# A fused attention and two-MLP kernel on one core: the first token unit's first MLP is cut into two tiles of 256 columns, and the second half of its attention levels moves into the first of them

## The chip, the cores and the metric

The kernel runs on one core of a Trainium2 chip. The metric is the device time in microseconds (us) of the whole program. The engines are named as in the profile: PE (TensorE, matmul), PEld (TensorE's weight loads), DVE (VectorE), ACT (ScalarE), POOL (GpSimd) and SP (SyncE, whose queue issues the DMAs).

## The reference

Three computations follow one another. A gated linear attention (4 batches, 8 heads, 768 tokens, head size 48) gives x. The first MLP has 2048 hidden columns and a clipped-square activation, the second has 1536 and a SiLU gate.

```python
f = 1.0 / (1.0 + np.exp(-f_logit))
for t in range(S):
    state = f[:, :, t, :, None] * state + einsum('bhd,bhe->bhde', k[:, :, t], v[:, :, t])
    y[:, :, t] = einsum('bhd,bhde->bhe', q[:, :, t], state)
x = y.transpose(0, 2, 1, 3).reshape(3072, 384)
h = x @ moe_w_in
g = where(h >= 1, h, where(h <= -1, 0, (h + 1) ** 2 / 4))
x = g @ moe_w_out
a = x @ moe2_w_gate
out = (a * sigmoid(a) * (x @ moe2_w_val)) @ moe2_w_out
```

## The kernel before

The 768 tokens are cut into six units of 128 tokens. With four batches a unit is a tile of 512 columns of x (`UT`), which are 16 pairs of batch and head pair (`BP`).

**Attention of a unit.** The gates are multiplied up a binary tree: levels m = 1, 2, 4, ... 64 combine the left and right blocks of 2m tokens. Each level has a step for each half of the batches (`g` = 0, 1; step `s` = 2 x level + g). A step is: ACT copies the right halves of the queries into `right_q` (`copy_right`, L681, two instructions), PE makes 32 small matmuls into one of three PSUM banks (`level`, L407), DVE takes the wanted entries of the first four levels into `scores` with a mask (`take_level`, L967, two instructions), DVE scales the queries (`scale_q`, L948), POOL scales the keys (`scale_k`, L1117) and multiplies the gates of the two blocks (`merge`, L1124). Level 16's result is taken by ACT (`take_blocks`, L693). Level 32 is `whole` (L420, taken at L705) and level 64 is `last_level` (L433, taken at L713, or at L723 in the first unit). Before the next level can run, its query copy needs `scale_q` of the level before, its matmuls need `scale_k` of the level before, and the scaling of level l needs the gates merged at level l-1. `outputs` then makes y for each batch (L463, L468, L474, L478), ACT and DVE split it in two fp32r parts (`split_y`, L747 and L993), and the state is carried on through `turn_keys` (L492) and `key_values` (L504). In units 2 to 5 ACT writes the diagonal into `scores` (`place_diag`, L662); in units 0 and 1 DVE makes `own_values` instead (L930) from `diag` (L911 or POOL's L1101, L917), and PE adds them in `outputs`.

**First MLP of a unit.** All its matrix products are three fp32r matmuls (hi x hi, lo x hi, hi x lo). A tile has 16 chunks. Chunk c is `hidden` (9 matmuls, L554 to L556), `clamp` on DVE (L1031), `square` on ACT (L800), `activate` on DVE (L1038), `split_g1` on ACT (L807) and on POOL (L1152), and, `LAG` = 2 chunks later, `project1` (9 matmuls, L568 to L570). `hidden(c)` waits for `activate(c-2)`, since there are two `hid` banks. The second MLP follows for the six units, with no attention beside it.

**Order.** Each engine has its own instruction stream in order, and each is written out by places. A tile has 32 places (`HS`), two for each chunk. While tile m's MLP runs, the places hold the attention of unit m+1 (place h), the tail of unit m (place h+32) and the lead of unit m+2 (place h-32, down to -13). The namedtuple `Plan` says at which place each step of a unit stands on every engine. `FIRST` is unit 0's plan: it runs ahead of all MLP work, with the two halves of the batches in alternation. `SECOND` is unit 1's, `USUAL` that of the others. Within a place each engine's stream has the attention steps and then, in fixed slots, its share of the MLP chunk. Splitting the weights of the first MLP also stands in these streams: ACT makes the hi parts (L786, L790), POOL the lo parts of w_in (L1139), DVE those of w_out (L1018). `keep_warm` (L511) makes matmuls whose results nobody reads, during unit 0's steps. SP's queue issues the loads of each unit in order, each behind a wait for the buffer.

Of the kernel before, what the change touches and what calls it, by code (L numbers as in the profile page):

```python
# [13 lines left out]
P = 128  # L14
# [32 lines left out]

WHOLE0 = STEPS
# [21 lines left out]
FIRST = Plan(own=(), diag=(18, 20), own_v=(21, 22), place=(), sigmoid=(-6, -5), gated=(-6, -4),  # L70
             copy=(-6, -4, 1, 3, 5, 7, 9, 11, 13, 15, 17, 19), step=(0, 2, 4, 6, 8, 10, 12, 14, 16, 18),
             take=(2, 4, 6, 8, 10, 12, 14, 16), block_take=(20, 21), scale=(-5, 2, 3, 5, 7, 9, 11, 13, 15, 17, 19, 19),
             turn=(0, 2, 4, 6, 8, 10, 12, 14, 16, 18, 20, 20, 22, 22), whole=20, whole_take=22, last=22, last_take=23,
             decay=24, y=(24, 24, 24, 24), y_out=(24, 24, 25, 25), tk=HS, tk_out=(HS, HS, HS),
             kv=HS + 2, state=HS + 3, state_place=HS + 5)


def usual(levels, whole, last, y, **others):
# [6 lines left out]
             turn=[h + g for h in levels + (whole, last) for g in range(2)], whole=whole, whole_take=whole + 1,  # L85
             last=last, last_take=last + 1, decay=y + 1, y=(y, y, y, y), y_out=(y, y, y + 1, y + 1),
# [4 lines left out]
SECOND = usual((6, 9, 12, 14, 16), 18, 21, 23, own=(9, 11), diag=(17, 18), own_v=(19, 20), place=(), sigmoid=(-2, -1),  # L91
               gated=(-1, 1))
# [4 lines left out]
W2_EARLY = 5  # L97
W2_SLOTS = (8, 10, 12)
# [11 lines left out]
def turns(m, h):  # L110

    now = [(m, h + HS)] if m >= 0 else []
    if m + 1 < UNITS:
        now.append((m + 1, h))
    if m + 2 < UNITS and h - HS >= H_FIRST:
        now.append((m + 2, h - HS))
    return now


def fill(a, i):  # L120

    return a * FILLS + i
# [7 lines left out]
def merges(a, s):  # L130

    return sum(SCALES if 0 < b < UNITS - 1 else SCALES - 2 for b in range(a)) + s


def build(nc, f, q, k, qt, kt, v, w_in, w_out, w_gate, w_val, w2_out, masks, ident, x1, out):
# [46 lines left out]
    values = att("values", [P, BP, P])  # L182
    q_tok = att("q_tok", [P, B * DM])
# [8 lines left out]
    keys_tok = [at(n, o, [P, BP * 2 * D + R - D]) for n, o in (("keys_tok0", X + 2 * KC * UT * 4), ("keys_tok", A))]  # L192
# [26 lines left out]
    half_took = sem("half_took")  # L219
# [37 lines left out]

# [3 lines left out]
    def chunk2(u, c):  # L261
        return UNITS * FC1 + u * FC2 + c

    @block.sync
    def _(sp):
        def load_f(a, gs=(0, 1)):
            if a == 1:
                sp.wait_ge(filled, fill(0, Y0))
                sp.wait_ge(k_scaled, SCALES)
                sp.wait_ge(g_merged, merges(0, COPIES))  # L270
            elif a > 1:
                sp.wait_ge(filled, fill(a, 0))
# [36 lines left out]
        def store(u):  # L309
            sp.wait_ge(acc_took, (UNITS + u + 1) * KC)  # L310
# [949 lines left out]
```

## Time and profile before

| | us |
|---|---|
| median of 3 runs | 1028.82 (1027.88 to 1028.92) |
| the profiled execution's own time | 1029.0 |
| its span, first to last instruction | 1027.2 |
| mean granted TensorE clock | 0.995 of full speed |
| PE busy in the span | 994.6 (97%) |
| DVE, ACT, POOL busy | 489.2, 466.1, 427.3 |

The span is read as a row of stages: unit 0's attention alone, the first MLP's six tiles with the attention of the later units beside them, then the second MLP. The time of a stage is set by the engine whose wait ends last in it. PE's busy time uses modelled ends that overlap for matmuls in a row, so a matmul's pace is read from the distance of the starts.

### The profile page before, as it was taken

Reading aid. Unit: us, or ns where it says so; the run is one execution under the profiler, and the core shown is the slowest. Engines: PE = TensorE matmul, PEld = TensorE weight load, DVE = VectorE, ACT = ScalarE, POOL = GpSimd, SP = SyncE. Lnnn points to the kernel's source line nnn. Section 1 sums busy time; section 2 is a strip of 40 time slices with the busy share of each in tenths; the row PEclk is TensorE's granted clock in tenths of the full one; section 3 lists DMA queues with packets and bytes.
Section 4 is the critical chain, followed back from the end, with each engine's and each line's share of the span. In section 5 each row is a group of like instructions: output and inputs, shape, how many; then the busy total and the mean of one; then the engine's idle time right before and its main releaser. Section 6 shows DMA issues by size and latency. Waiting matters only on the chain.

```text
span 1027.2 us, 19928 instructions
## 1 busy us (share of the span) xinstructions
PE 994.6 (97%) x8277; PEld 828.3 (81%) x8277; DVE 489.2 (48%) x615; ACT 466.1 (45%) x851; POOL 427.3 (42%) x360
## 2 busy tenths in 40 slices
PE   4789999999999999999999999999999999999998
PEld 4668688888888888888888888888888888888886
DVE  7879948745954874584355422222222222232221
ACT  5865667657667765766355322221222222221221
POOL 6759736652763665385265222222222222222222
PEclk9999999999999999999999999999999999999999
DMA  9540133015005201300541010010100100000000
GB/s 353 197 157 2 63 108 151 1 45 184 32 3 173 86 2 51 116 32 2 185 139 47 1 62 1 10 53 1 58 4 1 62 1 1 32 0 1 31 1 32
DMA packets 17802, 63.61 MB, mean 62 GB/s; under 512 B 1968, under 2 KB 2352, under 8 KB 16944
## 3 DMA queue, kind: packets, MB, share of 16 engines
q1 hardware_dynamic: 17712, 62.33, 16.8%
q8 instruction: 66, 1.08, 0.4%
q14 instruction: 24, 0.20, 0.1%
HBM read 52.89 MB, written 9.44 MB: 61 GB/s over the span
## 4 chain that ended last, share of the span: by engine, by line
PE 89%; POOL 4%; issue 2%; DVE 2%; ACT 1%; DMA 1%; SPq 0%; ACTq 0%; POOLq 0%; DVEq 0%
PE acc L568 11%; PE acc L569 10%; PE acc L570 10%; PE bank L595 7%; PE bank L594 7%; PE bank L596 7%; PE hid L554 6%; PE hid L556 6%; PE hid L555 6%; PE bank L407 4%; PE hid L595 2%; PE hid L594 2%; PE hid L596 2%; POOL keys L1117 2%; PE bank L474 2%
## 5 line engine op out<-in xcount | busy, mean ns | idle before, releaser
L1159 POOL TENSOR_TENSOR g_lo<-prod,g_hi 128x512 fp32r<-128x512 f32 x72 | 93.1, 1293 | 347.7 <-ACT g_hi L846 347.7
L1152 POOL TENSOR_TENSOR g_lo<-act_tmp,g_hi 128x512 fp32r<-128x512 f32 x96 | 127.3, 1326 | 166.2 <-ACT g_hi L807 166.2
L1050 DVE TENSOR_TENSOR sig<-sig,bank 128x512 f32<-128x512 f32 x72 | 49.5, 688 | 275.4 <-ACT sig L840 275.4
L846 ACT CAST g_hi<-prod 128x512 fp32r<-128x512 f32 x72 | 44.7, 621 | 248.1 <-PE acc L570 248.1
L1117 POOL TENSOR_TENSOR keys<-keys,gates 128x512 f32<-128x512 f32 x82 | 107.9, 1317 | 73.3 <-PE bank L407 48.3
L554 PE MATMUL hid<-x_hi,win_hi 128*128 128x512 f32 (+1 forms) x291 | 117.0, 402 | 2.8 <-DVE act_tmp L1038 2.4
L568 PE MATMUL acc<-g_hi,wout_hi 128*128 128x512 f32 x288 | 114.2, 397 | 1.2 <-POOL g_lo L1152 1.2
L556 PE MATMUL hid<-x_hi,win_lo 128*128 128x512 f32 (+1 forms) x291 | 113.7, 391 | 0.0
L555 PE MATMUL hid<-x_lo,win_hi 128*128 128x512 f32 (+1 forms) x291 | 113.4, 390 | 0.0
L569 PE MATMUL acc<-g_lo,wout_hi 128*128 128x512 f32 x288 | 112.3, 390 | 0.0
L570 PE MATMUL acc<-g_hi,wout_lo 128*128 128x512 f32 x288 | 112.2, 390 | 0.0
L681 ACT COPY right_q<-queries 64x512 f32<-64x512 f32 x144 | 91.0, 632 | 37.3 <-PE bank L407 20.0
L967 DVE COPY_PREDICATED scores<-mask,bank 64x512 f32<-64x512 int32 x96 | 98.9, 1030 | 7.5 <-PE bank L407 6.2
L1031 DVE TENSOR_SCALAR act_tmp<-hid 128x512 f32<-128x512 f32 x96 | 65.9, 687 | 68.9 <-PE hid L556 68.9
L807 ACT CAST g_hi<-act_tmp 128x512 fp32r<-128x512 f32 x96 | 59.5, 619 | 79.9 <-DVE act_tmp L1038 79.6
L1038 DVE TENSOR_TENSOR act_tmp<-hid,act_tmp 128x512 f32<-128x512 f32 x96 | 66.0, 688 | 51.5 <-ACT act_tmp L800 50.8
L594 PE MATMUL bank<-x_hi,wg_hi 128*128 128x512 f32 x216 | 84.0, 389 | 0.0
L595 PE MATMUL bank<-x_lo,wg_hi 128*128 128x512 f32 x216 | 84.0, 389 | 0.0
L596 PE MATMUL bank<-x_hi,wg_lo 128*128 128x512 f32 x216 | 84.0, 389 | 0.0
L840 ACT ACTIVATE sig<-bank 128x512 f32<-128x512 f32 x72 | 43.1, 598 | 89.9 <-PE bank L596 89.9
L407 PEld LDWEIGHTS bank<-right_q,keys 128*64 128x64 f32 x1920 | 61.9, 143 | 26.8 <-issue 18.9
L568 PE MATMUL acc<-g_hi,wo_hi 128*128 128x512 f32 x213 | 82.9, 389 | 0.0
(102 smaller groups left out, 1932.9 us busy)
## 6 DMA issues: line engine op xcount, KB each, us to landing
gates<-in_f_dram SPq DMA_DIRECT2D x12, 512.0 KB, 5.1
queries<-in_q_dram SPq DMA_DIRECT2D x12, 512.0 KB, 4.9
keys<-in_k_dram SPq DMA_DIRECT2D x12, 512.0 KB, 4.7
values<-in_v_tok_dram SPq DMA_DIRECT2D x6, 1024.0 KB, 7.5
q_tok<-in_q_tok_dram SPq DMA_DIRECT2D x12, 384.0 KB, 7.7
k_tok<-in_k_tok_dram SPq DMA_DIRECT2D x12, 384.0 KB, 8.2
x_dram<-x_out SPq DMA_DIRECT2D x6, 768.0 KB, 3.3
x_raw<-x_dram SPq DMA_DIRECT2D x6, 768.0 KB, 5.5
```

Of the source, the lines that this page charges most:

```text
L407: last = pe.matmul(of(a, s)[rows(half), x * R:(x + 1) * R], keys[:, bp, half * HALF:(half + 1) * HALF], right_q[:, bp, half].rearrange("p ...
L554: pe.matmul(o, hi, x_hi[m % 2][:, kc, t], start=(kc == 0), stop=False)
L555: pe.matmul(o, hi, x_lo[m % 2][:, kc, t], start=False, stop=False)
L556: last = pe.matmul(o, lo, x_hi[m % 2][:, kc, t], start=False, stop=(kc == KC - 1))
L568: pe.matmul(o, hi, g_hi[:, c % RING], start=first, stop=False)
L569: pe.matmul(o, hi, g_lo[:, c % RING], start=False, stop=False)
L570: last = pe.matmul(o, lo, g_hi[:, c % RING], start=False, stop=last_chunk)
L594: pe.matmul(o[c % 2][:, :], hi, x_hi[u % 2][:, kc], start=(kc == 0), stop=False)
L595: pe.matmul(o[c % 2][:, :], hi, x_lo[u % 2][:, kc], start=False, stop=False)
L596: last = pe.matmul(o[c % 2][:, :], lo, x_hi[u % 2][:, kc], start=False, stop=(kc == KC - 1))
L1117: pool.tensor_tensor(kl, kl, right.broadcast_to([P, BP // 2 * P // (2 * m), m]), ALU.mult).then_inc(k_scaled, 1)
L1152: pool.tensor_tensor(g_lo[:, c % RING, :], act_tmp[:, 2 + c % 2, :], g_hi[:, c % RING, :].bitcast(F32), ALU.subtract).then_inc(g_lo_done, 1)
```

## The change

Unit 0's columns go through the first MLP as two tiles of 256 columns (batches 0 and 1, then batches 2 and 3), so there are seven tiles (`TILES`) in place of six. Tile 0 has no attention of unit 1's levels beside it but the second half's levels of unit 0; tile 1 has unit 1. `FIRST` is written anew: the first half's steps stand at places -30 to -11 ahead of all MLP work, its outputs at -9; the second half's first level at -8, its next four at 1, 4, 7 and 10, `whole` at 13, `last` at 16, its outputs at 19, the keys' turn at 22 and the state at 25 to 28, all in tile 0. Bank order, semaphore counts and the take of `whole` and `last` are by half for unit 0. Unit 1's plan begins earlier in its tile. The weights' splits are spread over other places: three of w_in's eight lo parts and four of its hi parts stand ahead of tile 0 with one hi part of w_out; the rest, and all eight lo parts of w_out, stand in tile 0. The loads of the first half come first in SP's queue.

```diff
+PER_HALF = NL + 3
+FIRST_TK0 = 2 * PER_HALF
+TILES = UNITS + 1
...
-FIRST = Plan(own=(), diag=(18, 20), own_v=(21, 22), place=(), sigmoid=(-6, -5), gated=(-6, -4),
-             copy=(-6, -4, 1, 3, 5, 7, 9, 11, 13, 15, 17, 19), step=(0, 2, 4, 6, 8, 10, 12, 14, 16, 18),
-             take=(2, 4, 6, 8, 10, 12, 14, 16), block_take=(20, 21), scale=(-5, 2, 3, 5, 7, 9, 11, 13, 15, 17, 19, 19),
-             turn=(0, 2, 4, 6, 8, 10, 12, 14, 16, 18, 20, 20, 22, 22), whole=20, whole_take=22, last=22, last_take=23,
-             decay=24, y=(24, 24, 24, 24), y_out=(24, 24, 25, 25), tk=HS, tk_out=(HS, HS, HS),
-             kv=HS + 2, state=HS + 3, state_place=HS + 5)
+FIRST = Plan(own=(), diag=(-14, 11), own_v=(-13, 14), place=(), sigmoid=(-32, -20), gated=(-32, -12),
+             copy=by_half((-31, -28, -25, -22, -19, -16), (-9, -5, 2, 5, 8, 11)),
+             step=by_half((-30, -27, -24, -21, -18), (-8, 1, 4, 7, 10)),
+             take=by_half((-29, -26, -23, -20), (-6, 2, 5, 8)), block_take=(-15, 11),
+             scale=by_half((-31, -28, -25, -22, -19, -16), (-8, 1, 4, 7, 10, 13)),
+             turn=by_half((-30, -27, -24, -21, -18, -15, -11), (-7, 1, 4, 7, 10, 13, 17)),
+             whole=(-15, 13), whole_take=(-12, 14), last=(-12, 16), last_take=(-10, 17),
+             decay=HS, y=(-9, -9, 19, 19), y_out=(-9, -9, 19, 20), tk=22, tk_out=(23, 23, 24),
+             kv=25, state=26, state_place=28)
...
-SECOND = usual((6, 9, 12, 14, 16), 18, 21, 23, own=(9, 11), diag=(17, 18), own_v=(19, 20), place=(), sigmoid=(-2, -1),
-               gated=(-1, 1))
+SECOND = usual((0, 3, 6, 9, 12), 15, 18, 21, own=(-7, -6), diag=(-3, -2), own_v=(13, 14), place=(), sigmoid=(-8, -7),
+               gated=(-6, -5))
...
-W2_EARLY = 5
-W2_SLOTS = (8, 10, 12)
+W1_HI = ((-21, -18, -14, -11), (0, 2, 4, 6))
+W1_LO = ((-14, -10, -6), (3, 5, 7, 9, 11))
+W2_HI = ((-6,), (1, 3, 5, 7, 9, 11, 13))
+W2_LO = ((), (0, 2, 4, 6, 8, 10, 12, 14))
...
+def columns(m):
+    return slice(0, UT) if m > 1 else slice(m * UT // 2, (m + 1) * UT // 2)
...
-            dve.tensor_scalar(act_tmp[:, c % 2, :], hid[c % 2][:, :], 1.0, -1.0, ALU.min, ALU.max).then_inc(clamped, 1)
+            t = columns(m)
+            dve.tensor_scalar(act_tmp[:, c % 2, t], hid[c % 2][:, t], 1.0, -1.0, ALU.min, ALU.max).then_inc(clamped, 1)
...
-                if a == 0 and s >= WARM_FROM:
+                if a == 0 and h < 0 and s % 2 == 0 and s >= WARM_FROM:
                     keep_warm(WARM)
...
-        for m in range(UNITS):
+        for m in range(TILES):
             for c in range(FC1):
                 hidden(m, c)
```

## Rows read from the trace of the kernel before

**Rows 1.** Windows, five stages: PE, PEld, DVE, ACT, POOL busy, clock, DMA.

```profile
0.00:57.10 57.10, 34.55 (x741) 31.73 (x742) 40.32 (x43) 37.19 (x62) 42.69 (x37) 0.94 0.76 281
57.10:76.00 18.90, 16.07 (x133) 13.50 (x134) 17.42 (x17) 12.66 (x20) 9.51 (x6) 0.91 0.35 113
76.00:129.00 53.00, 50.26 (x603) 39.64 (x602) 49.19 (x54) 31.66 (x56) 43.40 (x37) 1.00 0.09 31
129.00:159.00 30.00, 29.62 (x474) 26.00 (x474) 14.12 (x20) 20.24 (x52) 9.98 (x9) 1.00 0.45 159
159.00:250.00 91.00, 91.00 (x1048) 75.96 (x1047) 58.41 (x76) 60.43 (x121) 49.93 (x46) 1.00 0.24 86
```

**Rows 2.** PE's timeline in unit 0's attention: start, duration, line, [idle before].

```profile
8.67 1.98 PE L407 MATMUL bank<-right_q,keys 128*64 128x64 f32 x32 [8.67 <-ACT right_q L681]
...
39.87 1.10 PE L420 MATMUL bank<-right_q,keys 128*32 128x64 f32 x64 [2.04 <-ACT right_q L681]
...
48.67 0.86 PE L463 MATMUL bank<-eye,own_values 128*32 128x128 f32 x24
...
50.22 0.84 PE L463 MATMUL bank<-eye,own_values 128*32 128x128 f32 x24
```

**Rows 3.** DVE's timeline: a scaling, then masked copies of two levels of unit 1.

```profile
28.86 0.69 DVE L948 TENSOR_TENSOR queries<-queries,gates 128x512 f32<-128x512 f32 x1
...
77.58 5.41 DVE L967 COPY_PREDICATED scores<-mask,bank 64x512 f32<-64x512 int32 x4 [0.23 <-PE bank L407]
...
97.99 2.96 DVE L967 COPY_PREDICATED scores<-mask,bank 64x512 f32<-64x512 int32 x4
```

**Rows 4.** PE's timeline beside tile 0: a level, and tile 1's first matmul.

```profile
76.38 2.09 PE L407 MATMUL bank<-right_q,keys 128*64 128x64 f32 x64
...
158.93 0.39 PE L554 MATMUL hid<-x_hi,win_hi 128*128 128x512 f32 x1
```

**Rows 5.** ACT's timeline ahead of tile 0: a query copy and a weight split.

```profile
36.31 1.25 ACT L681 COPY right_q<-queries 64x512 f32<-64x512 f32 x2
...
49.06 0.83 ACT L790 CAST wout_hi<-wout_raw 128x768 fp32r<-128x768 f32 x1
```

**Rows 6.** Window with the takes of block, whole and last: length, ACT busy, clock.

```profile
39.75:49.07 9.32, 8.18 (x22) 0.82 0.38 122
```

**Rows 7.** DVE's groups by form in the window 57 to 140: busy, mean ns.

```profile
L948 DVE TENSOR_TENSOR queries<-queries,gates 128x512 f32<-128x512 f32 x14 | 16.7, 1215 | 1.9 <-POOL gates L1124 1.0 <-PE bank L433 0.6 <-ACT right_q L681 0.2
L1018 DVE TENSOR_TENSOR wout_lo<-wout_raw,wout_hi 128x768 fp32r<-128x768 f32 x7 | 9.9, 1432 | 0.0
L1031 DVE TENSOR_SCALAR act_tmp<-hid 128x512 f32<-128x512 f32 x12 | 8.2, 679 | 0.5 <-PE hid L556 0.5
L993 DVE TENSOR_TENSOR x_lo<-bank,x_hi 128x384 fp32r<-128x384 f32 x5 | 2.8, 557 | 9.0 <-ACT x_hi L747 9.0
```

**Rows 8.** PE's timeline, hidden: narrow (256 columns), then wide (512).

```profile
57.31 0.28 PE L555 MATMUL hid<-x_lo,win_hi 128*128 128x256 f32 x1
...
58.02 0.28 PE L555 MATMUL hid<-x_lo,win_hi 128*128 128x256 f32 x1
...
74.25 0.39 PE L554 MATMUL hid<-x_hi,win_hi 128*128 128x512 f32 x1
...
74.93 0.39 PE L554 MATMUL hid<-x_hi,win_hi 128*128 128x512 f32 x1
```

**Rows 9.** PE's timeline where its pace falls.

```profile
68.46 0.47 PE L554 MATMUL hid<-x_hi,win_hi 128*128 128x512 f32 x1 [2.17 <-DVE act_tmp L1038]
...
69.41 0.63 PE L554 MATMUL hid<-x_hi,win_hi 128*128 128x512 f32 x1
69.84 0.63 PE L555 MATMUL hid<-x_lo,win_hi 128*128 128x512 f32 x1
```

**Rows 10.** ACT's timeline, one of unit 2's four diagonals beside tile 0's end.

```profile
149.31 2.46 ACT L662 ACTIVATE scores<-eye,diag 128x128 f32<-128x128 f32 x8
```

**Rows 11.** POOL's timeline: eight lo parts of w_in in a row.

```profile
48.23 15.80 POOL L1139 TENSOR_TENSOR win_lo<-win_raw,win_hi 128x768 fp32r<-128x768 f32 x8
```

More of the change, by code:

```diff
@@ L182, in build @@
     values = att("values", [P, BP, P])
+    tok = place
     q_tok = att("q_tok", [P, B * DM])
@@ L317, in store_last, with load_first @@
                 sp.dma_start(out[UNITS - 1][:, dm], result[:, dm, :]).then_inc(stored, 16)
-        for g in range(2):
+        def load_first(g):
             load_f(0, (g,))
@@ L406, in level @@
                 for half in range(2):
-                    last = pe.matmul(of(a, s)[rows(half), x * R:(x + 1) * R],
+                    last = pe.matmul(t[rows(half), x * R:(x + 1) * R],
                                      keys[:, bp, half * HALF:(half + 1) * HALF],
@@ L503, in key_values @@
                     k = (2 * bp + e) * D
-                    last = pe.matmul(of(a, i)[rows(e), x * D:(x + 1) * D], keys_tok[min(a, 1)][:, k:k + R],
+                    last = pe.matmul(bank[kv_fill(a, g) % 3][rows(e), x * D:(x + 1) * D], keys_tok[min(a, 1)][:, k:k + R],
                                      values[:, bp, d:d + D], start=True, stop=True)
@@ L517, in attention @@
                     pe.wait_ge(const_in, 16)
-                if a == 0 and s >= WARM_FROM:
+                if a == 0 and h < 0 and s % 2 == 0 and s >= WARM_FROM:
                     keep_warm(WARM)
-            if h == PLANS[a].whole:
-                whole(a)
-                if a == 0:
+            for g in placed(PLANS[a].whole, h):
+                whole(a, g)
+                if a == 0 and g == 0:
                     keep_warm(WARM)
-            if h == PLANS[a].last:
-                last_level(a)
-                if a == 0:
+            for g in placed(PLANS[a].last, h):
+                last_level(a, g)
+                if a == 0 and g == 0:
                     keep_warm(WARM_LAST)
@@ L566, in project @@
                 hi, lo = (t[:, c % 2, dm * P:(dm + 1) * P] for t in w[c // 2][0:2])
-                o = acc[dm][:, :]
-                pe.matmul(o, hi, g_hi[:, c % RING], start=first, stop=False)
-                pe.matmul(o, hi, g_lo[:, c % RING], start=False, stop=False)
-                last = pe.matmul(o, lo, g_hi[:, c % RING], start=False, stop=last_chunk)
+                o = acc[dm][:, t]
+                pe.matmul(o, hi, g_hi[:, c % RING, t], start=first, stop=False)
+                pe.matmul(o, hi, g_lo[:, c % RING, t], start=False, stop=False)
+                last = pe.matmul(o, lo, g_hi[:, c % RING, t], start=False, stop=last_chunk)
             last.then_inc(out_done, 1)
@@ L1084, in _ @@
                         split_wb(2, c - 10)
-        activate(UNITS - 1, FC1 - 1)
+        activate(TILES - 1, FC1 - 1)
         for u in range(UNITS):
```

435 lines of the change are left out of this document (236 added, 199 removed).

## The prediction

> **What bounds the kernel now.** I read the windows by stage first, then the timelines of PE, DVE, ACT and POOL in the first 160 us, then the groups. From 159 us on PE has no idle time beside attention [rows 1], so nothing that the change does there can pay or cost: all that it can win lies ahead. In the first 57.1 us PE is busy for only 34.55 us [rows 1], a good part of that with matmuls that keep it warm. That stage begins with the first level at 8.67 and ends with four outputs from 48.67 on [rows 2]: ten level steps, whole, last, outputs. DVE is its engine with the least rest (40.32 us, though it has little in the first and the last ten), since each step of the first two levels takes two masked copies of 1.35 us, and of the next two levels two of 0.74 [rows 3].
>
> The second thing to see is what comes behind. From 76 to 129 us unit 1's levels run beside the wide tile 0: DVE is busy for 49.19 of 53 us and POOL for 43.40, and yet PE loses only 53 - 50.26 = 2.7 us [rows 1]. This stage stands just at balance: wide chunks cover the levels, with nothing to spare. The change takes PE work out from beside this DVE work.
>
> **The change part by part**
>
> **1. The prologue gets short.** Only the first half's chain stands ahead of tile 0. A level goes: scale queries 0.7 [rows 3], copy 1.25 [rows 5], 32 matmuls 2.09 / 2 = 1.05 [rows 4], and masked copies (2.7 in the first two) stand in between, so 3.4 us a level. From 8.67 [rows 2] five levels bring whole to 25.7. After the last query copy ACT has half of the takes' 8.2 us [rows 6] and two weight splits of 0.83 [rows 5], 5.8 us, so outputs can start near 31.6. Two outputs at 50.22 - 48.67 = 1.55 each [rows 2] and the split of the second, 0.56 on DVE [rows 7] behind about as much on ACT, end at 35.9. DVE's order (diag, own values, gating of the second half) ends about there too. I take 37 for the first MLP matmul, with 35 (no gaps) and 42 (4.4 us a level: masked copies, and scaling and merging that hinder each other) as bounds. Against 57.1 that is **-20.1**.
>
> **2. PE work that moves behind it.** Four level steps at 1.05 to 1.15, half of whole (0.55, [rows 2]), half of last, which I take at 0.7, and two outputs at 1.55: **+8.9**. It was PE work before too, but where PE was waiting. The second half's first level stays ahead. Turning the keys and the state's matmuls cost the same in either place. The warm matmuls left out lay in the prologue's waits and count nothing.
>
> **3. Narrow matmuls.** Six distances from 57.31 to 58.02 give 0.118 us for 256 columns, three from 74.25 to 74.93 give 0.227 for 512 [rows 8]. Two tiles of 288 narrow ones for 288 wide: 576 x 0.118 - 288 x 0.227 = **+2.6**. The Trainium skill ("TensorE: Matmul & The Clock Gate", Back-to-back issue gap) gives a warm gap of N / 2.4 + 2.5 ns; by it the doubling would cost 0.7 us. The rows show the larger floor, and they decide.
>
> **4. Old waits that go.** From 57.1 to 159 PE was idle for 2.8 + 2.7 + 0.4 = 5.9 us [rows 1], and nine matmuls behind the 2.17 us wait went at 0.43 in place of 0.227 [rows 9], 1.9 more. The new order overlays all this: **-7.8**.
>
> Without a new wait that makes -16.4. The question is how much comes back.
>
> **5. New waits in tile 0.** A chunk now gives PE only 18 x 0.118 = 2.1 us, and hidden(c) waits for activate(c-2), which stands in DVE's queue behind attention steps. DVE's chunk work shrinks less. No row has 256 columns; 0.557 for 384 and 0.679 for 512 [rows 7] give an estimate of 0.43, so 0.86 a chunk. Beside it, in chunks 0 and 1, DVE has the masked copies of the half's first level (2.7, at place -6), a scaling 1.2, a w_out split 1.4 [rows 7] and masked copies 2.7. So activate(0) ends some 8.4 us after the tile begins, where PE comes to it at 3.3: 5 us lost. In chunks 2 to 7 DVE has four scalings (4.8), three w_out splits (4.2), masked copies 3.0, diag and own values some 3.5, and 6 x 0.86, together 20.7; PE has 12.7 of MLP, two levels and whole, and some 1.2 more, 16.8. That is 4 more, of which I take 3 (own values fit behind). At places 26 and 27 unit 1's gating and two state additions stand against a PE chunk of 2.1: 1.5. Together **+9.5**; from 4 (all scalings at 0.69, DVE a chunk ahead) to 14.
>
> **6. New waits in tile 1.** Unit 1 has a level (both halves) every three places, that is one and a half chunks: PE 3.2 + 2.1 = 5.3 us. DVE needs for the first and second level 5.4 of masked copies, 2.4 of scaling and 1.3 of MLP, 9.1; for the next two 3.0 + 2.4 + 1.3 = 6.7; for the fifth 3.7 [rows 3, 7]. Five levels: 35.3 against 26.5, and own values (2) follow. DVE can go in ahead by about a chunk: **+8**, from 3 to 12. Beside the wide tile the same three places gave PE 6.1 + 2.1 = 8.2 us, which is why it just held before.
>
> **7. ACT at the end of tile 1.** Unit 2's four diagonals, 2.46 us each [rows 10], stand in places 25 to 28. Before, two wide chunks and the state's matmuls covered them; now PE has some 9 us in chunks 12 to 14 for what takes ACT 13.5 with squares, splits and key copies, and ACT has no lead, since it waited for the outputs just before. **+3**, from 0 to 5.
>
> **8. Clock.** PE fell to the lower of its two levels, 1.2 GHz, behind the waits before 69 us, which cost 1.9 us [rows 9]; from 76 on the granted clock was 1.00 through 2.7 us of shorter waits [rows 1]. For waits of 3 to 5 us in chunk 1 and in tile 1 I count **+1**, from 0 to 6: a slow stretch inside a stage that DVE bounds is mostly hidden.
>
> **9. Costs nothing.** POOL's five lo parts of w_in, 2 us each [rows 11], stand in tile 0 three chunks ahead of their use; with halved g_lo parts POOL's sum stays below DVE's. If they came late, hidden(6) and later would wait. Unit 1's gates are loaded behind the second half's last level, place 17, and read at place 24, with outputs and key turns between, over 10 us; if late, unit 1's gating is. The store of tile 0 stands in SP's queue ahead of unit 2's tokens, which are needed 17 places later. From tile 2 on the order is the old one.
>
> **The sum.** -16.4 + 9.5 + 8 + 3 + 1 = +5.1. The profiled execution took 1029.0 for a span of 1027.2 and the median of the runs is 1028.8: 1034.1 by the one, 1033.9 by the other. I say **1033.9**.
>
> **Rivals**
>
> **A. DVE's order absorbs the load: faster.** Steps 5 to 8 come to under 14.4 in place of 21.5. For it: beside the wide tile DVE was over 90% busy and PE lost 2.7 us [rows 1], and a scaling takes 0.69 where nothing hinders it [rows 3]. Against: there PE's work in three places was as long as DVE's, now it is 1.4 to 3.8 us shorter for each level. With waits of 11 in all it is -5.4, 1023.4; with 8, 1020.4. Chance 0.26.
>
> **B. Gain and waits cancel.** Waits of 14.4 to 18.4 put it within 2 us: 1029. Chance 0.17.
>
> **C. The clock decides: slower by much.** Place: chunks 1 to 7 of tile 0 and 0 to 6 of tile 1, where PE waits for DVE in each chunk. Price: a narrow chunk at 1.2 GHz takes 4.2 in place of 2.1 us; four such chunks that DVE's queue doesn't cover are 8.5 us, so 1042. It decides from where the low level outlasts the chunk with the wait. Against: the clock stayed at 1.00 through the short waits from 76 to 129 [rows 1]. The same page of the Trainium skill (HAM oscillation) tells of a kernel whose thin bursts of matmuls with idle gaps fell back to the half clock each time; by that rule this rival would be the likely one, while the trace shows it only once behind the prologue. Chance 0.08.
>
> **D. The prologue isn't short.** If the half's chain waits for the second half's loads, the first weights or a slow clock (the first level took 1.98 us, [rows 2]) and MLP starts at 42, the sum is +10, 1039. Chance 0.12.
>
> **How the numbers follow.** My own case (waits of 18.4 to 28) has 0.37 and lies at 1031 to 1040. With C and D, slower by over 0.2% (2 us, about what a measurement of this kernel can tell from no change) has 0.57, within it 0.17, faster 0.26. The range takes in B, D and most of A: 1021 to 1042.
>
> **What would show it.** Right: first MLP matmul at 35 to 40; PE idle for 8 to 12 us in each narrow tile, mostly at hidden and waiting for DVE's activation; DVE over 90% busy in the first half of each; the first matmul of tile 2 at 160 to 166, where tile 1's was at 158.93 [rows 4]. Wrong: PE busy over 95% through tiles 0 and 1, tile 2 beginning before 157, or a first MLP matmul after 42.

## The result, and the profile after

| | before | after |
|---|---|---|
| median, runs on the same chip | 1028.35 us (4 runs) | 1047.99 us (4 runs: 1046.56 to 1049.14) |
| profiled execution, span | 1027.2 | 1047.4 |
| first MLP matmul | 57.1 | 38.50 |
| first matmul of the wide tile behind it (after: tile 2, before: tile 1) | 158.93 | 178.75 |
| from the one to the other | 101.8 | 140.25 |
| behind it | 868.3 | 868.65 |

The change makes the kernel slower: ratio 1.0187, 95% interval 1.0173 to 1.0201. The forecast was slower as well, but by 5.1 us; it became 19.6 by the medians and 20.2 in the span, outside the range of 1021 to 1042. I use the span in what follows.

PE's waits over the whole run show the place of the loss. Their rows are: engine, what it computes, line <- releaser: us in total, times, longest.

```profile
PE hid L641 <- DVE act_tmp L1116: 13.4, 7, 6.2
PE bank L490 <- ACT right_q L768: 8.5, 1, 8.5
PE acc L655 <- POOL g_lo L1229: 7.5, 10, 1.7
PE bank L490 <- POOL keys L1193: 4.1, 3, 1.7
```

The 8.5 us are the program's start, and 3.4 of the 4.1 for POOL's keys lie in the prologue. The others lie in the two narrow tiles: `hidden` waits for `activate`, `project1` for POOL's `g_lo`, a level for POOL's keys. From tile 2 on both kernels take the same time within 0.4 us, as the table's last row says. That is a balance: tile 1's last two chunks of `project1` fall there and are narrow (2.0 us less than two wide ones), and tile 2's first chunk runs at the lower clock (3.84 us in place of 2.04). So the loss is in the 140.25 us between the first MLP matmul and tile 2. The windows of after by stage, with the columns of [rows 1]:

```profile
0.00:38.50 38.50, 23.37 (x412) 21.44 (x413) 24.65 (x25) 21.76 (x37) 21.89 (x22) 0.96 0.84 320
38.50:49.00 10.50, 3.72 (x50) 3.27 (x50) 10.38 (x10) 3.97 (x8) 7.81 (x5) 0.86 0.00 0
49.00:74.50 25.50, 20.25 (x237) 18.56 (x237) 19.19 (x28) 15.57 (x33) 18.26 (x16) 0.92 0.01 2
74.50:102.40 27.90, 25.98 (x369) 24.87 (x370) 17.48 (x29) 17.47 (x37) 19.45 (x14) 1.00 0.61 209
102.40:139.00 36.60, 32.18 (x531) 29.96 (x529) 35.34 (x49) 22.47 (x48) 28.64 (x28) 0.95 0.17 56
139.00:178.70 39.70, 34.14 (x612) 32.14 (x609) 15.67 (x29) 25.98 (x70) 16.61 (x19) 0.96 0.30 108
```

Beside each stage I set the PE work that it holds, added up as the prediction does (chunks at 2 x 9 x 0.118 us, attention steps at their own durations): 3.4, 16.8, 25.4, 28.4 and 31.1 us for the last five (estimates to some 0.3 us each). What a stage is longer than that is its loss (chunk 2 begins at 49.08, so the first stage counts 10.6 and the second 25.4):

| stage | DVE busy | lost | forecast |
|---|---|---|---|
| tile 0, chunks 0 and 1 | 99% | 7.2 | 5 |
| tile 0, chunks 2 to 7 | 75% | 8.6 | 3 |
| tile 0, rest | 63% | 2.5 | 1.5 |
| tile 1 to 139 | 97% | 8.2 | 8 |
| tile 1 from 139 | 39% | 8.6 | 3, and 1 for the clock |

The losses are 35.1 us together, the forecast of steps 5 to 8 was 21.5. Two rows stand out: in chunks 2 to 7 and in tile 1's second half most of the loss came where DVE was busy for only 75% and 39%: there it isn't the throughput of DVE that binds.

PE's timeline at the places that matter (start, duration, what, idle before):

```profile
38.50 0.36 PE L641 MATMUL hid<-x_hi,win_hi 128*128 128x256 f32 x1 [0.21 <-DVE x_lo L1069]
...
49.08 0.55 PE L641 MATMUL hid<-x_hi,win_hi 128*128 128x256 f32 x1 [6.18 <-DVE act_tmp L1116]
49.43 0.41 PE L642 MATMUL hid<-x_lo,win_hi 128*128 128x256 f32 x1
49.64 0.41 PE L643 MATMUL hid<-x_hi,win_lo 128*128 128x256 f32 x1
...
61.38 0.28 PE L641 MATMUL hid<-x_hi,win_hi 128*128 128x256 f32 x1
62.34 0.28 PE L643 MATMUL hid<-x_hi,win_lo 128*128 128x256 f32 x1
...
176.69 0.55 PE L655 MATMUL acc<-g_hi,wout_hi 128*128 128x256 f32 x1 [1.74 <-POOL g_lo L1229]
178.75 0.63 PE L641 MATMUL hid<-x_hi,win_hi 128*128 128x512 f32 x1
179.18 0.63 PE L642 MATMUL hid<-x_lo,win_hi 128*128 128x512 f32 x1
```

`hidden(2)` waits 6.18 us. Behind that wait narrow matmuls start 0.21 apart (49.43 to 49.64), at 1.2 GHz (the granted clock is 0.50 from 47 to 52); at 61.38 eight distances take 0.96 us, 0.120 each. Tile 2 too begins at 1.2 GHz, 0.43 apart, as [rows 9] did.

What DVE and POOL did in the 6.18 us, in their timelines:

```profile
38.87 2.69 DVE L1043 COPY_PREDICATED scores<-mask,bank 64x512 f32<-64x512 int32 x2
41.59 0.42 DVE L1108 TENSOR_SCALAR act_tmp<-hid 128x256 f32<-128x256 f32 x1
42.05 1.75 DVE L1024 TENSOR_TENSOR queries<-queries,gates 128x512 f32<-128x512 f32 x1
43.72 2.24 DVE L1094 TENSOR_TENSOR wout_lo<-wout_raw,wout_hi 128x768 fp32r<-128x768 f32 x1
45.88 2.59 DVE L1043 COPY_PREDICATED scores<-mask,bank 64x512 f32<-64x512 int32 x2
48.51 0.42 DVE L1116 TENSOR_TENSOR act_tmp<-hid,act_tmp 128x256 f32<-128x256 f32 x1
```

```profile
41.42 1.83 POOL L1215 TENSOR_TENSOR win_lo<-win_raw,win_hi 128x768 fp32r<-128x768 f32 x1
43.21 1.94 POOL L1193 TENSOR_TENSOR keys<-keys,gates 128x512 f32<-128x512 f32 x1
```

The order is the one that step 5 gave, but two terms are longer: the scaling takes 1.75 (0.69 where it is free, [rows 3]) and the split 2.24 (0.95 for the same one at 85.39). Both end about 0.6 and 0.8 us behind the POOL instruction that runs beside them (43.25, 45.15). The clamp and the activation of a 256-column chunk take 0.42, as estimated, and the masked copies in front take 2.69 and 2.59.

In chunks 4 to 6 the delay passes from engine to engine. POOL's timeline, then ACT's:

```profile
64.14 1.56 POOL L1193 TENSOR_TENSOR keys<-keys,gates 128x512 f32<-128x512 f32 x1
65.78 0.90 POOL L1200 TENSOR_TENSOR gates<-gates 128x32 f32<-128x32 f32 x1
66.63 0.72 POOL L1229 TENSOR_TENSOR g_lo<-act_tmp,g_hi 128x256 fp32r<-128x256 f32 x1
```

```profile
65.41 1.25 ACT L768 COPY right_q<-queries 64x512 f32<-64x512 f32 x2
66.68 1.49 ACT L781 COPY scores<-bank 16x256 f32<-16x256 f32 x4
68.19 0.83 ACT L861 CAST wout_hi<-wout_raw 128x768 fp32r<-128x768 f32 x1
68.93 0.41 ACT L871 ACTIVATE act_tmp<-act_tmp 128x256 f32<-128x256 f32 x1
```

A chunk passes clamp (DVE), square (ACT), activate (DVE), hi part (ACT), lo part (POOL). The square at 68.93 stands behind 3.6 us of attention and weight work on ACT, the lo part at 66.63 behind 2.5 us on POOL. PE's longest wait in this stage, 1.70 us ahead of chunk 8, ends with an activation on DVE (73.92) that stands behind 3.9 us of scaling, split and `own_values`. PE's timeline, then DVE's:

```profile
74.48 0.36 PE L641 MATMUL hid<-x_hi,win_hi 128*128 128x256 f32 x1 [1.70 <-DVE act_tmp L1116]
```

```profile
72.06 1.94 DVE L1006 TENSOR_TENSOR own_values<-values,diag 128x384 f32<-128x384 f32 x2
```

Each engine has idle time, none is full, and yet PE waits, since the chunk two later may not begin before this one is through. With wide tiles a chunk gave PE 4.1 us of cover for each such detour, now it gives 2.1.

### The profile page after: what moved, and what is told of

The parts are those of the page before. It is cut to its first block, busy times and chain, and to the rows that moved or that the text cites. A ratio compares the mean times of both kernels' runs of the same rounds, so it can differ in the third digit from the quotient of the medians.

```text
span 1047.4 us, 20626 instructions
## 1 busy us (share of the span) xinstructions
PE 1004.2 (96%) x8532; PEld 848.0 (81%) x8532; DVE 492.7 (47%) x647; ACT 470.2 (45%) x890; POOL 435.6 (42%) x376
## 3 DMA queue, kind: packets, MB, share of 16 engines
q1 hardware_dynamic: 18368, 62.33, 16.8%
## 4 chain that ended last, share of the span: by engine, by line
PE 88%; DVE 4%; issue 3%; POOL 2%; ACT 0%; ACTq 0%; DVEq 0%; POOLq 0%
PE acc L655 11%; PE acc L656 10%; PE acc L657 10%; PE bank L682 7%; PE bank L681 7%; PE bank L683 7%; PE hid L641 6%; PE hid L643 6%; PE hid L642 6%; PE bank L490 4%; PE hid L682 2%; PE hid L681 2%; PE hid L683 2%; PE bank L564 2%; DVE scores L1043 1%
## 5 line engine op out<-in xcount | busy, mean ns | idle before, releaser
L1229 POOL TENSOR_TENSOR g_lo<-act_tmp,g_hi 128x512 fp32r<-128x512 f32 (+1 forms) x112 | 135.8, 1212 | 173.5 <-ACT g_hi L879 168.5
L641 PE MATMUL hid<-x_hi,win_hi 128*128 128x512 f32 (+1 forms) x336 | 126.3, 376 | 13.6 <-DVE act_tmp L1116 13.4
L655 PE MATMUL acc<-g_hi,wout_hi 128*128 128x512 f32 (+1 forms) x336 | 124.3, 370 | 7.5 <-POOL g_lo L1229 7.5
L642 PE MATMUL hid<-x_lo,win_hi 128*128 128x512 f32 (+1 forms) x336 | 121.8, 362 | 0.0
L656 PE MATMUL acc<-g_lo,wout_hi 128*128 128x512 f32 (+1 forms) x336 | 121.0, 360 | 0.0
L657 PE MATMUL acc<-g_hi,wout_lo 128*128 128x512 f32 (+1 forms) x336 | 120.9, 360 | 0.0
L879 ACT CAST g_hi<-act_tmp 128x512 fp32r<-128x512 f32 (+1 forms) x112 | 62.5, 558 | 99.7 <-DVE act_tmp L1116 99.4
L1108 DVE TENSOR_SCALAR act_tmp<-hid 128x512 f32<-128x512 f32 (+1 forms) x112 | 68.2, 609 | 71.8 <-PE hid L643 71.8
L1116 DVE TENSOR_TENSOR act_tmp<-hid,act_tmp 128x512 f32<-128x512 f32 (+1 forms) x112 | 68.4, 611 | 59.0 <-ACT act_tmp L871 58.0
L641 PEld LDWEIGHTS hid<-x_hi,win_hi 128*128 128x128 f32 x336 | 64.3, 192 | 25.7 <-issue 8.7
```

The lines of the kernel that those rows point to most:

```text
L641: pe.matmul(o, hi, x_hi[x][:, kc, t], start=(kc == 0), stop=False)
L642: pe.matmul(o, hi, x_lo[x][:, kc, t], start=False, stop=False)
L655: pe.matmul(o, hi, g_hi[:, c % RING, t], start=first, stop=False)
L656: pe.matmul(o, hi, g_lo[:, c % RING, t], start=False, stop=False)
L657: last = pe.matmul(o, lo, g_hi[:, c % RING, t], start=False, stop=last_chunk)
L1229: pool.tensor_tensor(g_lo[:, c % RING, t], act_tmp[:, 2 + c % 2, t], g_hi[:, c % RING, t].bitcast(F32), ALU.subtract).then_inc(g_lo_done, 1)
```

## The experiments

My theory after the result: in tile 0 the loop's slack of two chunks (two `hid` banks, two `g` slots) is too short in time once a chunk is 2.1 us, and the queues of DVE and POOL are out of step with it; in tile 1 it is DVE's throughput, then ACT's diagonals. Rivals: the clock, bare throughput of DVE in tile 0 too, and the moved half itself rather than the narrow tiles. Thirteen kernels ran. Changes in time are against after's median. The intervals of the ratios leave each change open by some 2 to 3 us, so those of 2 us are hardly clear of noise; lengths of tiles are from one trace of each kernel.

**A third bank and a longer ring.** The three narrow accumulators fit in two banks, so the third can be a third `hid` bank; `g` and its temporaries get four half-width slots, and `project1` runs four chunks behind.

```diff
+def slot(m, c):
+    return slice(0, UT) if m > 1 else slice(c // 2 % 2 * UT // 2, (c // 2 % 2 + 1) * UT // 2)
...
+        return hid[c % 2][:, :] if m > 1 else (*hid, acc[2])[(m * FC1 + c) % 3][:, 0:UT // 2]
...
-            if n >= 2:
-                pe.wait_ge(activated, n - 1)
+            if n >= 3:
+                pe.wait_ge(activated, n - 2 if m < 2 else n - 1)
```

> The changed kernel with more slack in the two narrow tiles: the accumulators of a narrow tile are packed in two PSUM banks, so that a third bank takes hidden chunks, g and the activation's temporaries have four halves, and project runs four chunks behind hidden in place of two. Work of every engine unchanged. If the new waits come from the short loop (hidden waits for the activation two chunks back, project for g_lo two chunks back, while each stands behind attention steps in an in-order queue), PE's idle time between the first MLP matmul (38.5) and tile 2 (178.7), 24 us, falls to 10 to 14 and the time by 10 to 16 us, to 1032 to 1038. If it is the sum of DVE's work beside a tile with half of PE's work (DVE bounds by throughput), slack of one or two chunks gives 2 to 5 us: 1043 to 1046.

1042.28 us, -5.7 (ratio to before 1.0133, interval 1.011 to 1.0155). The clamps of chunks 2 and 8 start at 49.88 and 71.15, 21.3 apart, in place of 51.37 and 76.20, 24.8; PE's work there is 16.8. Tile 1 hardly got shorter (76.8 from its first clamp to tile 2's, 78.0 in after). The waits moved:

```profile
PE bank L508 <- POOL keys L1211: 7.1, 5, 1.7
PE hid L659 <- DVE act_tmp L1134: 4.3, 2, 2.6
```

`hidden`'s waits fell from 13.4 to 4.3, and the levels' for POOL's keys rose from 4.1 to 7.1 (3.4 of each lie in the prologue). So slack was a cause, but 5.7 came of the 10 to 16 that the theory expected, which is nearer to the 2 to 5 of its rival; the four runs differ by 3.7 us (1040.93 to 1044.62). Many of the waits left are at the levels, so their chain seems to stand behind the slack.

The same without the third bank, the longer ring alone:

```diff
-                if c >= LAG:
-                    project1(m, c - LAG)
-                elif m > 0:
-                    project1(m - 1, c - LAG + FC1)
+                while done <= chunk1(m, c) - (4 if m < 2 else LAG):
+                    project1(*divmod(done, FC1))
+                    done += 1
```

> The changed kernel with project four chunks behind hidden in the narrow tiles and four halves for g and the temporaries, but with two banks for hidden as before: the part of the slack experiment that takes away only the waits at project. If those waits (4.9 us in tile 0, 2.6 in tile 1) are a loss of their own, the time falls by 4 to 6 us, as much as the whole slack experiment gave (5.7). If the third bank made that gain, under 2 us: 1046 to 1048, with the waits moved to the hidden matmuls.

1045.87 us, -2.1, where 4 to 6 or under 2 was expected. Of the 5.7 the ring is some 2 and the bank the rest; from clamp 2 to clamp 8 it is 2.1 of 3.5 (22.7 us).

**The half's levels back ahead of tile 0**, tiles still narrow. All steps of the second half run at places -9 to -1.

```diff
-             copy=by_half((-31, -28, -25, -22, -19, -16), (-9, -5, 2, 5, 8, 11)),
-             step=by_half((-30, -27, -24, -21, -18), (-8, 1, 4, 7, 10)),
+             copy=by_half((-31, -28, -25, -22, -19, -16), (-9, -8, -7, -6, -5, -4)),
+             step=by_half((-30, -27, -24, -21, -18), (-8, -7, -6, -5, -4)),
```

> The changed kernel with the second half's levels and outputs of unit 0 put back ahead of all MLP work, behind the first half's; the two narrow tiles, unit 1's plan and the weight splits stay. It undoes the move and leaves the narrow tiles. First MLP matmul at 57 to 62 in place of 38.5. If the levels in tile 0 cost there about what they save ahead, tile 0 (63.9 us) falls to 40 to 46 and the time is 1044 to 1052. If the move is the gain that the sum without new waits says (PE work of 9 us for 20 us of prologue) and the loss is all in tile 1, it is 1054 to 1060.

1052.78 us, +4.8 (1.0236, 1.0212 to 1.0261); the first MLP matmul is at 65.99, later than the 57 to 62 expected. Windows of tile 0 and of tile 1:

```profile
66.00:107.30 41.30, 37.94 (x350) 36.50 (x351) 27.00 (x46) 25.90 (x52) 27.16 (x21) 1.00 0.27 98
107.30:183.40 76.10, 64.52 (x1138) 59.84 (x1137) 50.30 (x77) 47.61 (x116) 44.08 (x47) 1.00 0.24 83
```

This splits the change in two. Moving the half shortens the prologue by 27.5 (65.99 to 38.50; the two halves one behind the other take 66, while before they alternated and took 57.1) and lengthens tile 0 by 22.6 (41.3 to 63.9). Tile 1 takes 76.1 here and 76.4 in after: its loss against some 60 us of PE work has nothing to do with the moved half. It comes of what stands beside the narrow tile 1: unit 1's levels, and at its end unit 2's diagonals.

**The clock.** Matmuls that nobody reads, in unused columns of an accumulator: 16 behind place 3 of tile 0 and 20 in chunks 2, 14 and 15 of tile 1.

```diff
+                fill_in(m, {(0, 1): 16, (1, 2): 8, (1, 14): 4}.get((m, c), 0))
```

> The changed kernel with matmuls whose results nobody reads, at four places where PE waits and its granted clock then falls: 16 ahead of the third hidden chunk of tile 0, and 8, 4 and 8 in chunks 2, 14 and 15 of tile 1. If the lower clock behind these waits is a cause of its own (it holds in some 9 us of PE's work, which makes 4 to 6 us), the time falls by 3 to 6 us, to 1042 to 1045, and the granted clock is 1.00 at 49 to 53 and at 179 to 182. If DVE's queue covers the slow stretches, as I forecast, it stays within 1 us or rises by up to 2.

1046.07 us, -1.9 (1.0165, 1.0149 to 1.0181). The granted clock was whole in all three places:

```profile
38.50:60.00 21.50, 16.58 (x203) 15.60 (x202) 18.59 (x24) 11.73 (x21) 14.18 (x13) 1.00 0.01 2
100.00:120.00 20.00, 19.00 (x292) 17.76 (x290) 19.02 (x23) 9.94 (x21) 15.41 (x14) 1.00 0.30 101
160.00:180.00 20.00, 19.29 (x198) 18.18 (x197) 10.01 (x17) 17.76 (x52) 4.84 (x6) 1.00 0.56 203
```

The stretches at 1.2 GHz hold some 6.7 us of extra PE time in after (49.1 to 53, 117.9 to 121.3, 176.7 to 182.7). Taking them away gives 1.9, between the two expectations: in the rest PE only came earlier to the next wait. In the trace 1.4 of the gain are in the two tiles (138.9 us for 140.25) and 1.9 behind tile 2's start (866.8 for 868.65); that is more than by the medians, since after's profiled run is the slowest of its four. Rival C falls as the main cause.

**The lo parts of the weights.** These two kernels leave a computation out: only 8 of each 384 columns of the lo part of w_out (on DVE), or 8 of each 256 of w_in's (on POOL, five parts), are made, and the matmul uses the hi part in its place.

```diff
+            r = slice(0, 8)
-            dve.tensor_tensor(wout[i][1][:, :, :], wout[i][2][:, :, :], wout[i][0][:, :, :].bitcast(F32), ALU.subtract
+            dve.tensor_tensor(wout[i][1][:, :, r], wout[i][2][:, :, r], wout[i][0][:, :, r].bitcast(F32), ALU.subtract
```

> The changed kernel with DVE's eight lo parts of w_out in tile 0 cut from 768 to 16 columns each, and the matmul that reads them reads the hi part (the product with w_out's lo part is replaced). PE, ACT and POOL have the same work; DVE has some 12 us less in tile 0 (eight of about 1.5). If the first half of tile 0 is bounded by what DVE has to do ahead of each activation, tile 0 (63.9 us from first matmul to tile 1's) falls by 5 to 8 and the time to 1040 to 1043. If DVE had room and the loop's latency through ACT and POOL sets the pace, under 3 us: 1045 to 1048. Tile 1 stays at 76 us.

> The changed kernel with POOL's five lo parts of w_in in tile 0 cut from 768 to 24 columns each, and the hidden matmul that reads the lo part reads the hi part (that product is replaced). POOL has 9 us less in tile 0 (five of 1.84). The forecast costed them at nothing since DVE is the one that bounds. If so, the time stays within 1.5 us. If POOL's order holds g_lo, the scaled keys and the merged gates up, the waits at project in tile 0 (4.9 us) go and the time falls by 3 to 5 us, to 1043 to 1045.

1042.16 us (-5.8) and 1045.26 us (-2.7). The times are as expected (the second 0.3 us above its bound), the traces less so: tile 0 is 3.5 us shorter in the first, between its two expectations, and 1.4 in the second, where `project1`'s waits in tile 0 fell from 4.9 to 3.1 only. POOL's parts, which step 9 costed at nothing, cost some 1.4 to 2.7 us. With both left out:

> Both cuts at once in the changed kernel: DVE's lo parts of w_out to 16 columns and POOL's five lo parts of w_in in tile 0 to 24 (both products with a lo part use the hi part). Singly they gave 5.8 and 2.7 us. If DVE and POOL are bounds one after the other, the gains add: 8.5, 1039.5. If they stand in each other's way (in the trace of e4_w2lo the subtraction of 16 columns at 43.76 still took 1.46 us and ended with POOL's instruction, at 45.2), taking both away frees more than the sum: 10 to 14 us, 1034 to 1038, and DVE's short subtractions take under 0.3 us where POOL is free.

1043.04 us, -5.0, a miss: neither the sum nor more, but no more than w_out's alone. In the trace tile 0 is 3.9 us shorter, for 3.5 and 1.4. That both shorten the same waits is the likely reading. With both and the slack of the first experiment:

> Slack and both cuts at once: the third bank for hidden and four halves (e1_slack), DVE's lo parts of w_out to 16 columns and POOL's five of w_in to 24 (both products use the hi part). From chunk 2 to chunk 8 of tile 0 (clamp to clamp) PE has 16.8 us of work and took 24.8; the slack alone made it 21.3, both cuts 21.8. If queue order and the in-order work of DVE and POOL are the whole loss there, both together bring it to 17 to 19 and the time to 1036 to 1039. If the chain of the second half's levels is a bound of its own (copy, matmuls, scaling and merging, each behind MLP steps in its queue), it stays at 20 to 21.5 and the time at 1040 to 1042.

1039.06 us, -8.9 (1.0097, 1.0082 to 1.0112), 1.8 short of the sum of 5.7 and 5.0. Clamps 2 and 8 start at 49.55 and 68.54, 19.0 apart, in place of 24.8 in after, 21.3 with the slack and 21.8 with both cuts. PE's longest wait there:

```profile
51.33 1.65 PE L508 MATMUL bank<-right_q,keys 128*64 128x64 f32 x32 [2.25 <-DVE scores L1061]
```

Against 16.8 of PE work, 5.8 of the 8 us lost between these clamps are thus placed: 3.5 in the slack and 2.3 in the weights' work on DVE and POOL, or 3.0 in the weights' work and 2.8 in the slack, by which is taken first. Some 2 us are left. The trace shows a level that waits 2.25 us for DVE's masked copies, and a stretch at 1.2 GHz behind it (52.9 to 54.9); how the 2 us divide between them was not tried.

**Unit 1's levels spread over both tiles**: unit 0 complete ahead of tile 0, its state at places 0 to 6, and unit 1's levels at places -20, -14, -8, -2 and 4 in place of 0 to 12.

```diff
-SECOND = usual((0, 3, 6, 9, 12), 15, 18, 21, own=(-7, -6), diag=(-3, -2), own_v=(13, 14), place=(), sigmoid=(-8, -7),
-               gated=(-6, -5))
+SECOND = usual((-20, -14, -8, -2, 4), 10, 15, 21, own=(-25, -24), diag=(-16, -15), own_v=(13, 14), place=(),
+               sigmoid=(-26, -25), gated=(-24, -23))
```

> The kernel with the whole of unit 0 ahead (e2_ahead, 1052.8), narrow tiles kept, and unit 1's levels spread over both narrow tiles in place of the second alone: unit 0's keys and state at places 0 to 6 of tile 0, unit 1's levels at -20, -14, -8, -2 and 4, whole at 10, last at 15. PE's work is the same as in e2_ahead. If a narrow chunk is no loss by itself and the loss comes from the density (a level every three narrow places, DVE's 9 us against PE's 5.3), the two tiles, 117.4 us there, fall to 103 to 108 and the time to 1039 to 1044. If narrow chunks lose in any order (short loops, thin bursts of matmuls), 1048 to 1053.

1062.69 us, +14.7 (1.0326, 1.031 to 1.0342), a miss. The two tiles read:

```profile
66.80:133.30 66.50, 52.41 (x606) 49.13 (x607) 51.85 (x68) 35.13 (x67) 44.33 (x36) 0.90 0.17 60
133.30:193.30 60.00, 54.99 (x882) 52.10 (x881) 28.38 (x55) 39.29 (x101) 26.32 (x33) 0.99 0.30 105
```

Tile 1, rid of four of the five levels, takes 60.0 us in place of 76.4. Some 8.3 of these 16.4 us are the levels' own matmuls (four at 2.08). The other 8 are loss that went, as much as tile 1 loses up to 139 in after: there the density of the levels was the cause. The loss that stays, some 9 us, is about that of its second half. But tile 0 takes 66.5 in place of 41.3, of which 8.3 are the matmuls that moved. In it PE waits once for 5.79 us, behind three POOL instructions in a row (a product of queries and keys, a lo part of w_in, again such a product; 80.68 to 87.74) that stand ahead of a `g_lo`:

```profile
89.02 0.55 PE L655 MATMUL acc<-g_hi,wout_hi 128*128 128x256 f32 x1 [5.79 <-POOL g_lo L1229]
```

**DVE in tile 1.** The masked copies of unit 1's first two levels at half width; the other half of these entries isn't taken, so 5.3 us of DVE work go.

```diff
+                n = BP // 2 if a == 1 and li < 2 else BP
+                last = dve.copy_predicated(o[:, 0:n], level_mask(li, half)[:, 0:n],
```

> The changed kernel with unit 1's masked copies of the first two levels at half width (half of those scores is left out), eight instructions of 1.35 to 0.7 us: 5.3 us less for DVE in the first five chunks of tile 1, no other work changed. If DVE's sum bounds the first half of tile 1, as forecast (9.1 us for DVE against 5.3 for PE in three places), tile 1 (76.3 us from first to next tile's first matmul) falls by 4 to 5.5 and the time to 1042.5 to 1044. If another loop sets the pace there, under 2 us.

1044.05 us, -3.9 (1.015, 1.0127 to 1.0173), of which 3.2 in tile 1 itself (102.86 to 176.05). Each us of DVE work there costs about 0.6, less than I expected: DVE bounds this stage, but not alone.

**ACT at tile 1's end.** Unit 2's diagonal with one activation in place of eight for each batch; the other entries aren't written.

```diff
-            for x in range(PAIRS):
-                for e in range(2):
+            for x in range(PAIRS if a > 2 else 1):
+                for e in range(2 if a > 2 else 1):
```

> The changed kernel with one of eight instructions of each of unit 2's four diagonals (one unit's diagonal is left out for the most part), so ACT's four steps of 2.46 us at the end of tile 1 take 0.31 each. If ACT bounds the end of tile 1 as forecast (3 us) the time falls by 3 to 6 us with the clock's fall behind it, to 1042 to 1045; if other waits take their place, by under 1 us.

1043.02 us, -5.0 (1.0138, 1.0122 to 1.0153), as expected. In the trace tile 1 is 3.6 us shorter, and the clock stays whole at its end, which gives 2.0 more behind it. ACT's timeline in after shows how chunk 12's square stands between two diagonals:

```profile
165.05 2.46 ACT L749 ACTIVATE scores<-eye,diag 128x128 f32<-128x128 f32 x8
167.40 0.41 ACT L871 ACTIVATE act_tmp<-act_tmp 128x256 f32<-128x256 f32 x1
167.71 2.44 ACT L749 ACTIVATE scores<-eye,diag 128x128 f32<-128x128 f32 x8
```

**Better versions.** With the slack, the weights' work moved out of the first chunks, unit 1's first level at -2, unit 2's diagonals further apart and ten warm matmuls in chunk 1:

```diff
-SECOND = usual((0, 3, 6, 9, 12), 15, 18, 21, own=(-7, -6), diag=(-3, -2), own_v=(13, 14), place=(), sigmoid=(-8, -7),
+SECOND = usual((-2, 2, 6, 9, 12), 15, 18, 21, own=(-7, -6), diag=(-3, -2), own_v=(13, 14), place=(), sigmoid=(-8, -7),
-W2_LO = ((), (0, 2, 4, 6, 8, 10, 12, 14))
+W2_LO = ((), (3, 5, 7, 9, 11, 12, 14, 15))
```

> An attempt at a better version of the changed kernel, results unchanged: the slack of e1_slack, POOL's third lo part before the second half's first level and the others one chunk later, DVE's w_out parts from chunk 3 on (project is four chunks behind), unit 2's four diagonals two places apart, unit 1's first two levels at -2 and 2 in place of 0 and 3, ten matmuls that keep PE warm in chunk 1. If the waits are order and density as found, 1048.0 minus 5.7 (slack), 4 (diagonals and the clock behind them), 3 (first chunks) and 2 (levels) gives 1032 to 1037, still above the kernel before since tile 1 remains bound by DVE. If these causes share one wait, 1038 to 1042.

> The version of e10_tuned with unit 1's levels back at 0, 3, 6, 9 and 12 (there the first level at -2 waited 5.6 us, with unit 1's keys just asked for), all else as in e10_tuned; results unchanged. It keeps the slack, the later weight parts, the diagonals two places apart and the ten warm matmuls. If that wait ate the gain, 1046.1 minus 5 to 7 gives 1039 to 1041, still 10 us above the kernel before. If the order of the weight parts is no gain beside the slack (1042.3), it is 1041 to 1043.

1046.11 us, a miss, and 1043.0 us, at the upper end of the second case. In the first, PE waits for 5.6 us. The second expectation puts this down to unit 1's first level and its loads; the trace doesn't. The wait is at the second half of the second level, and ends as its query copy lands (105.70 + 1.32 = 107.02). That copy stands on ACT behind the `g_hi` of a chunk, whose activation on DVE stood behind two pairs of masked copies and a split. PE's, ACT's and DVE's timelines:

```profile
107.12 1.97 PE L508 MATMUL bank<-right_q,keys 128*64 128x64 f32 x32 [5.64 <-issue]
```

```profile
105.39 0.40 ACT L904 CAST g_hi<-act_tmp 128x256 fp32r<-128x256 f32 x1 [5.77 <-DVE act_tmp L1141]
105.70 1.32 ACT L793 COPY right_q<-queries 64x512 f32<-64x512 f32 x2
```

```profile
97.84 2.71 DVE L1068 COPY_PREDICATED scores<-mask,bank 64x512 f32<-64x512 int32 x2
100.58 1.70 DVE L1119 TENSOR_TENSOR wout_lo<-wout_raw,wout_hi 128x768 fp32r<-128x768 f32 x1
102.31 2.58 DVE L1068 COPY_PREDICATED scores<-mask,bank 64x512 f32<-64x512 int32 x2
104.93 0.42 DVE L1141 TENSOR_TENSOR act_tmp<-hid,act_tmp 128x256 f32<-128x256 f32 x1
```

It is the wait ahead of chunk 2 of tile 0 once more: a chunk's activation behind several attention steps in DVE's queue. The second kernel leaves unit 1 where it was and is 3 us better, but no better than the slack alone (1042.28). Of all kernels here none comes near before; the best that compute everything are this one and the first experiment.

## Why the prediction was right or wrong

The direction was right, by its own sum: +5.1 against +20.2 in the span. Point by point:

**1, the short prologue: right.** 38.50 for 37, -18.6 for -20.1. Rival D, 42, did not come about.

**2 and 3, moved work and narrow pace: right.** 0.120 us for a narrow matmul, 0.118 said; over two tiles that is 576 x 0.002 = 1.2 us, which lies within the losses above. The larger floor of [rows 8] held.

**4, old waits that go: right**, but see 8: other slow stretches came in their place.

**5, new waits in tile 0: this is the step that failed.** +9.5 was said, with 14 as the upper end; tile 0 takes 63.9 us (38.50 to 102.38) for 45.6 of PE work and loses 18.3. Chunks 0 and 1 lost 7.2 for 5: activate(0) ends 10.4 us after the tile begins, for the 8.4 said. Of these 2.0 us 1.4 are scaling and split, which were taken at their means of 1.2 and 1.4 [rows 7] where POOL beside them makes them 1.75 and 2.24; most of the rest is a slip in the sum, whose terms with clamp and activation (0.86) make 8.9, not 8.4. Chunks 2 to 7 lost 8.6 for 3. There I compared the sum of DVE's work with the sum of PE's, and added the difference. DVE was busy for 19.19 us, less than the 20.7 that I gave it, and the stage took 25.5. What I left out is that with a slack of two narrow chunks, 4.2 us, a chunk's five steps over three in-order engines must fit between attention and weight steps that stand there in a row for up to 3.9 us on DVE, 3.6 on ACT and 2.5 on POOL. More slack gave 3.5 us there, less weight work on DVE and POOL 2.3 more, of the 8 lost between the clamps; some 2 stay open.

**6, tile 1 beside unit 1's levels: right.** +8 said, 8.2 measured, with DVE at 97%. As in chunks 0 and 1, comparing sums holds here, since DVE is full. That tile 1 took the same 76.1 with the half moved back, and lost some 8 us less with most levels taken out, shows from both sides that the levels' density makes the loss. The gain of 3.2 for 5.3 us of masked copies says that DVE's sum alone isn't all of it.

**7, ACT's diagonals: the mechanism right, the size off.** +3 was said, 5 at most. The stage lost 8.6; cutting the diagonals gives 5.0 back (in the trace 3.6 in tile 1, 2.0 behind it). The slow clock from 176.7 on is within that: it follows the waits that the diagonals make, and is gone without them. The other 5 us of the stage's loss were not traced to a cause.

**8, the clock: near.** +1 said; PE spent some 6.7 us more in slow stretches, but only 1.9 of it comes back when the clock is kept up. Rival C had the place right (chunks 2 and 3 of tile 0, behind the 6.18 us wait) and the price wrong: the slow stretch ended after four us of PE's work and lay in part beside waits that were there anyway. The rule of the Trainium skill that stood beside it ("TensorE: Matmul & The Clock Gate", HAM oscillation) comes from a kernel whose clock fell at each gap between its bursts of matmuls. The trace agrees in part: the clock fell at the 6.18 us wait, but in the two narrow tiles, with over 20 us of waits, only two times more.

**9, costs nothing: wrong for POOL's parts of w_in.** They cost 2.7 us by the medians and 1.4 in the trace's tile 0. I looked for them to be late at `hidden`; they never were. What they hold up is `g_lo`, and DVE beside them.

Together the forecast lacked 20.2 - 5.1 = 15.1 us: 1.5 from the prologue, 18.3 - 9.5 = 8.8 from tile 0, 0.2 and 4.6 from tile 1, 0.35 behind it, less 0.4 of PE work counted too high. With 18.3 in place of 9.5 in step 5 alone the sum would have been +13.9, just above the range.

Of the signs named for "right", the first MLP matmul (38.50) and tile 1 came out: PE idle for 10.0 us, DVE at 97% in the first half. Tile 0 did not: PE was idle for 13.9 us, not 8 to 12, with DVE at 82% from 38.5 to 74.5, not over 90%, and the wide tile began at 178.75 for 160 to 166.

Not tried: narrow tiles with the two halves in alternation ahead of tile 0, and unit 1's levels begun earlier together with earlier loads.

## What to carry to other kernels

Cutting a tile's columns in halves halves the time that each chunk covers, while the other work in the engines' queues keeps its grain. Before such a cut, don't only compare sums of busy time by stage: take the slack of the loop in us (buffers x chunk time) and set it against the longest single detours that stand between a chunk's steps on each engine. And if work is moved from a stage where PE waits to one where it doesn't, look at what the cover of that stage was worth before; here moving paid 27.5 and cost 22.6, and the narrow tile behind it lost 16.8 us more with or without the move.

## What the runs showed of the hardware

A VectorE operation with two SBUF inputs waits while GpSimd runs an instruction that reads SBUF. With w_out's lo part cut to 16 columns its own work is next to nothing; DVE's and POOL's timelines of that kernel:

```profile
43.76 1.46 DVE L1095 TENSOR_TENSOR wout_lo<-wout_raw,wout_hi 128x16 fp32r<-128x16 f32 x1
...
81.48 0.16 DVE L1095 TENSOR_TENSOR wout_lo<-wout_raw,wout_hi 128x16 fp32r<-128x16 f32 x1
```

```profile
43.25 1.94 POOL L1194 TENSOR_TENSOR keys<-keys,gates 128x512 f32<-128x512 f32 x1
```

At 43.76 it takes 1.46 us and ends with POOL's instruction (45.19), at 81.48, where POOL is idle, 0.16. The masked copies, which read PSUM, show 1.3 a piece in both cases seen above: 2.69 for two at 38.87, with POOL busy beside them, 2.59 at 45.88, with POOL idle for the second half of them. The Trainium skill ("SBUF — State Buffer", SBUF: two separate sides) says that the port pair which the two share is an exclusive lock for a whole instruction, also for a VectorE operation with two SBUF inputs; the trace agrees, with 1.46 against 0.16 us. For a cost estimate it means that a mean over such operations [rows 7] is a mixture of free and blocked ones, and that moving them beside other POOL work changes their price.
